# Attention products of all heads in whole float32, on row halves and column strips of TensorE

## The edit

All 32 heads keep whole float32 queries, keys, probabilities and values. The copies and subtractions that made high and low parts of them (`k_high`, `q_high`, `k_low`, `q_low`, `v_residue`, `v_last`, `low_part`) and their loads are gone. Two heads are loaded side by side, one on partitions 0 to 63, the other on 64 to 127, and a step now handles one query tile of both heads. Their scores go to two different PSUM banks. From step 23 on, and in steps 9 and 17, the scores of all steps use the same two banks. Value products are done in four strips of 32 output rows. Global scores use tiles of 64 rows and 32 columns, and global bursts all wait for the row maxima of the steps before.

```diff
             def scores(s):
-                m, u = divmod(s, 2)
...
-                if s >= 2:
-                    pe.wait_ge(bias_ok, 2 * (s - 1))
+                p, t = divmod(s, QT)
+                if t == 0:
+                    pe.wait_ge(kq_in[p % SLOTS], kq_loads(p))
+                if score_before(s) >= 0:
+                    pe.wait_ge(bias_ok, 2 * (score_before(s) + 1))
...
                 for j in range(2):
...
-                    for part in (k_hi, k_lo):
-                        last = mm(s_ps[:, s % 2, 256 * j:256 * (j + 1)], q_st[m % QSLOTS][:, P * t:P * (t + 1)],
-                                  part[m % KSLOTS][:, 160 * t:160 * t + 256],
-                                  j == 0 and part is k_hi, j == 1 and part is k_lo)
+                    k, q, _ = of_head(2 * p + j)
+                    last = mm(s_bank(s, j), q[:, P * t:P * (t + 1)], k[:, 160 * t:160 * t + 256], True, True)

             def global_scores(G):
...
-                for hh in range(GH):
-                    m = GH * G + hh
-                    for part in (k_hi, k_lo):
-                        for c in range(2):
-                            last = mm(g_ps(G)[:, c, 0:320], qg_st[m % HEADS][:, :],
-                                      part[m % KSLOTS][:, 64 + 320 * c:384 + 320 * c],
-                                      hh == 0 and part is k_hi, hh == GH - 1 and part is k_lo)
+                pe.wait_ge(bias_ok, 16 * (G + 1))
+
+                for i in range(2):
+                    for hh in range(GH):
+                        k, _, qg = of_head(GH * G + hh)
+                        c = (i + hh) % 2
+                        last = mm(g_ps(G)[SG * hh:SG * (hh + 1), c, 0:320], qg, k[:, 64 + 320 * c:384 + 320 * c],
+                                  True, True)

             def values(gp):
...
                 for j in range(2):
-                    t = 2 * u + j
+                    at = DV * (2 * (t % 2) + j)
                     for c, vc in ((0, t), (1, QT + t)):
...
-                        for n, (pp, vn) in enumerate(PARTS):
-                            last = mm(bank[:, DV * t:DV * (t + 1)],
-                                      (p_hi, p_lo)[pp][slot][:, P * (2 * j + c):P * (2 * j + c + 1)],
-                                      vp[vn][:, DV * vc:DV * (vc + 1)], c == 0 and n == 0, c == 1 and n == 4)
+                        for w in range(4):
+                            rows, col = slice(32 * w, 32 * (w + 1)), P * (2 * j + c) + 32 * w
+                            last = mm(bank[rows, at:at + DV], probs[slot][:, col:col + 32],
+                                      vv[p % SLOTS][:, j, DV * vc:DV * (vc + 1)], c == 0, c == 1)
```

More of the change, by code:

```diff
@@ L13 @@
 KW = 23 * SG
-KQW = KW + SL + SG
+QZ = KW + SL
+HEADW = QZ + SG
 GH = 4
 NHEADS = BATCH * HEADS
-NF = 12
-QZ = KW + SL
-HEADW = QZ + P
 NGROUPS = NHEADS // GH
 PAIRS = 2 * NHEADS
+TWOS = NHEADS // 2
 KT = DM // P
@@ L30 @@
 MASKED = -1.0e9
-KSLOTS, QSLOTS, VSLOTS, PSLOTS, HSLOTS = 6, 3, 7, 4, 3
+SLOTS, PSLOTS, HSLOTS = 4, 4, 3
 U0 = 23
@@ L96 @@
 T_LAST_U1 = max(k for k in range(len(T_SEQ)) if T_BANK[k] == 1)
-def stays_whole(use):
-    return use[0] == "T" and use[1] < 2 * NF or use[0] in ("G0", "G1") and GH * use[1] < NF
-LOWS = [sum(not stays_whole(use) for use in T_SEQ[:k + 1]) for k in range(len(T_SEQ))]
+LOWS = [sum(use[0] in ("LN", "Y") for use in T_SEQ[:k + 1]) for k in range(len(T_SEQ))]
+def score_bank(s):
+    return int(s < U0 and s % 2 == 1 and s not in (9, 17))
+def score_before(s):
+    return max([j for j in range(s) if score_bank(j) == score_bank(s)], default=-1)
+LAST_Y_SCORE = max(s for s in range(PAIRS) if score_bank(s) == 1)
 P_SEQ = [use for use in T_SEQ if use[0] in ("T", "G0", "G1")]
@@ L167, with attention_mlp @@
 W_BEFORE = [max([i for i in range(j) if W_SLOT[i] == W_SLOT[j]], default=-1) for j in range(24)]
-def attention_mlp(nc, kq2, kqT, vx, wall, gln, convw, ident, maskp, outT):
-    f32, f32r, f16, bf16 = mybir.dt.float32, mybir.dt.float32r, mybir.dt.float16, mybir.dt.bfloat16
+def attention_mlp(nc, kq2, vx, wall, gln, convw, ident, maskp, outT):
+    f32, f32r, bf16 = mybir.dt.float32, mybir.dt.float32r, mybir.dt.bfloat16
     ALU, ACT, AX = mybir.AluOpType, mybir.ActivationFunctionType, mybir.AxisListType
@@ L216, in attention_mlp @@
         a = ExitStack()
[L217 to L226, removed]
+        two = [sb(a, f"two{r}", [P, HEADW]) for r in range(SLOTS)]
+        vv = [sb(a, f"vv{r}", [P, 2, 8 * DV]) for r in range(SLOTS)]
         m_sb = [sb(a, f"m_sb{r}", [P, 512]) for r in range(2)]
@@ L229, in attention_mlp @@
         eg_sb = sb(a, "eg_sb", [P, 5 * P])
-        p_both = [sb(a, f"p_both{r}", [P, 512]) for r in range(PSLOTS)]
-        p_hi = [t[:, :].bitcast(f16)[:, 0:512] for t in p_both]
-        p_lo = [t[:, :].bitcast(f16)[:, 512:1024] for t in p_both]
+        probs = [sb(a, f"probs{r}", [P, 512]) for r in range(PSLOTS)]
         a.close()
@@ L275, in g_ps, with kq_loads @@
             return y_ps if G < 2 else s_ps
[L278 to L285, removed]
+        def of_head(m):
+            t = two[m // 2 % SLOTS][D * (m % 2):D * (m % 2 + 1), :]
+            return t[:, 0:KW], t[:, KW:QZ], t[:, QZ:HEADW]
+        def kq_loads(p):
+            return 16 * (p // SLOTS + 1 + (p % SLOTS == 0))
+        def s_bank(s, j):
+            return (y_ps if score_bank(s) else s_ps)[:, j, 0:256]
+        ones = probs[PSLOTS - 1][:, :].bitcast(bf16)[:, 0:512]
         ones_ok, ident_in = sem("ones_ok"), sem("ident_in")
         mask_in, const_in, const_ok = sem("mask_in"), sem("const_in"), sem("const_ok")
-        kq_in, kq1_in = [sem(f"kq_in{p}") for p in range(NF // 2)], sem("kq1_in")
         warm_ok = sem("warm_ok")
-        k_in = [sem(f"k_in{r}") for r in range(2)]
-        q_in = [sem(f"q_in{r}") for r in range(2)]
-        v_in = [sem(f"v_in{r}") for r in range(VSLOTS)]
+        kq_in = [sem(f"kq_in{r}") for r in range(SLOTS)]
+        v_in = [sem(f"v_in{r}") for r in range(SLOTS)]
         w_in = [sem(f"w_in{r}") for r in range(3)]
-        khi_ok, qhi_ok, qghi_ok = sem("khi_ok"), sem("qhi_ok"), sem("qghi_ok")
-        klo_ok, qlo_ok, qglo_ok = sem("klo_ok"), sem("qlo_ok"), sem("qglo_ok")
-        vres_ok, vend_ok = sem("vres_ok"), sem("vend_ok")
         s_ok, bias_ok, exp_ok = sem("s_ok"), sem("bias_ok"), sem("exp_ok")
@@ L318, in attention_mlp @@
         oe_ok, out_out = sem("oe_ok"), sem("out_out")
[L320 to L328, removed]
         def x_chunk(n):
@@ L363, in load_two, with load_v, v_load_step @@
             def load_two(p):
[L364 to L388, removed]
+                if p >= SLOTS:
+                    sp.wait_ge(gs_ok, (p - SLOTS) // 2 + 1)
+                sp.dma_start(two[p % SLOTS][:, :], kq2[p]).then_inc(kq_in[p % SLOTS], 16)
+            def load_v(p):
+                if p >= SLOTS:
+                    sp.wait_ge(pv_ok, V_IDX[("G", (p - SLOTS) // 2)] + 1)
+                sp.dma_start(vv[p % SLOTS][:, :, :], vx[2 * p:2 * p + 2].rearrange("h p c -> p h c")
+                             ).then_inc(v_in[p % SLOTS], 16)
+            def v_load_step(p):
+                return 4 * p - 6 if p < SLOTS else 8 * ((p - SLOTS) // 2) + 12
             def load_w(j):
@@ L490, in store_out @@
                         sp.dma_start(outT[b][:, m, CN * c:CN * (c + 1)], y_sb[:, m, :]).then_inc(out_out, 16)
-            sp.dma_start(two[0][0:D, 0:HEADW], kq2[0, 0:D]).then_inc(kq_in[0], 16)
-            sp.dma_start(two[0][D:P, 0:HEADW], kq2[0, D:P]).then_inc(kq1_in, 16)
+            sp.dma_start(two[0][0:D, :], kq2[0, 0:D]).then_inc(kq_in[0], 16)
             load_v(0)
             load_two(1)
-            for m in range(1, 3):
-                load_v(m)
+            load_v(1)
             sp.dma_start(g_sb[:, :], gln).then_inc(const_in, 16)
@@ L500, in _ @@
             for s in range(END):
-                for p in range(2, NF // 2):
+                for p in range(2, TWOS):
                     if 4 * p - 8 == s:
                         load_two(p)
[L504 to L511, removed]
+                    if v_load_step(p) == s:
+                        load_v(p)
                 for j in range(24):
@@ L559, in scores @@
+                if score_before(s) >= 0:
+                    pe.wait_ge(bias_ok, 2 * (score_before(s) + 1))
                 if s % 8 == 0 and s // 8 - 1 >= 2:
                     pe.wait_ge(gexp_ok, s // 8)
+                if s in (11, 19):
+                    pe.wait_ge(gexp_ok, s // 8)
                 for j in range(2):
-                    t = 2 * u + j
[L563 to L567, removed]
@@ L599, in read_from_bank @@
                 k = T_IDX[use]
-                if stays_whole(use):
+                if use[0] in ("LN", "Y"):
+                    pe.wait_ge(tlo_ok, LOWS[k])
+                else:
                     pe.wait_ge(thi_ok, k + 1)
-                else:
-                    pe.wait_ge(tlo_ok, LOWS[k])
             def transposed(use, blocks):
@@ L630, in extra_transposes @@
```

(130 more changed lines are left out.)

39 lines of the change are left out of this document (1 added, 38 removed).

## What the kernel has to compute

```python
# per head: 512 local rows, 32 global rows, depth 64
k_all = concatenate([k_g, k_l]); v_all = concatenate([v_g, v_l])
out_g = softmax(q_g @ k_all.T / 8) @ v_all               # 32 x 544
s_ll  = where(abs(i - j) <= 32, q_l @ k_l.T / 8, -1e9)   # band of 65
s_lg  = q_l @ k_g.T / 8
out_l = softmax(concatenate([s_lg, s_ll])) @ v_all
x = concatenate([out_g, out_l])                          # 544 rows, 512 wide
x = x + relu(layernorm(x) * g_ln @ w_ch1) @ w_ch2        # 512 -> 2048 -> 512
h = relu(x @ w_in)                                       # 512 -> 1024
out = (h * sigmoid(conv3(h))) @ w_out
```

## Baseline

| | |
|---|---|
| median of three runs | 772.27 us (772.0 to 772.67) |
| the profiled execution's own time / its span | 771.92 us / 770.1 us |
| TensorE busy over the span | 756.8 us, 98% |
| VectorE, ScalarE, GpSimd busy | 384.1, 323.4, 230.5 us |
| TensorE clock granted | full in all 40 slices |
| 40 to 80 us: TensorE, ScalarE, VectorE busy of 40 us | 38.28, 30.88, 25.28 us |
| 100 to 120 us: the same, of 20 us | 20.00, 11.94, 10.49 us |
| first part, start to start of the next block: whole float32 scores, value products, transposes | 1.06, 0.94, 0.44 us, 2.44 a step |
| ScalarE per attention step | two exponentials of 128x128 at 397 ns, two at 391 ns, one copy of 128x512 at about 550 ns |

### Profiler output for the unedited kernel

How to read it: one execution, slowest core, us unless ns; L and a number is a source line. 1 busy time by engine, 2 the same in 40 slices (tenths; PEclk the granted TensorE clock), 3 DMA queues, 4 the chain that set the end, 5 groups by cost and what they waited for, 6 DMA issues and landing times.

```text
span 770.1 us, 15545 instructions
## 1 busy us (share of the span) xinstructions
PE 756.8 (98%) x6022; PEld 687.9 (89%) x6022; DVE 384.1 (50%) x980; ACT 323.4 (42%) x818; POOL 230.5 (30%) x194
## 2 busy tenths in 40 slices
PE   9999999999999999999999999999989999999998
PEld 5777899889998898899989998888879999999997
DVE  4557565766575654522113122212256767766764
ACT  5778656565656542332222221101133334334333
POOL 0325543444444410232132521020202222222322
PEclk9999999999999999999999999999999999999999
DMA  9348743545247201452433584431534122120200
GB/s 325 107 169 253 204 128 95 168 140 178 64 145 215 73 29 59 126 174 96 133 129 109 164 255 155 125 125 55 163 95 133 38 80 88 59 88 31 88 30 30
DMA packets 89641, 94.81 MB, mean 123 GB/s; under 512 B 10208, under 2 KB 67808, under 8 KB 89568
## 3 DMA queue, kind: packets, MB, share of 16 engines
q1 hardware_dynamic: 89280, 93.55, 39.0%
q10 hardware_dynamic: 288, 0.26, 0.1%
HBM read 64.17 MB, written 29.62 MB: 122 GB/s over the span
## 4 chain that ended last, share of the span: by engine, by line
PE 90%; ACT 4%; DVE 3%; issue 2%; POOL 0%; ACTq 0%; DVEq 0%
PE u_ps L548 36%; PE y_ps L548 26%; PE s_ps L548 18%; PE t_ps L610 5%; PE o_ps L548 5%; DVE ln_n L902 1%; ACT e_sb L1030 1%; ACT p_both L1057 1%; ACT e_sb L1033 1%; PE u_ps L610 1%; DVE m_sb L815 0%; DVE gmax L822 0%; ACT xn L1073 0%; DVE p_both L830 0%; ACT kk L1012 0%
## 5 line engine op out<-in xcount | busy, mean ns | idle before, releaser
L924 DVE SCALAR_TENSOR_TENSOR hb<-u_ps,hb 128x384 fp32r<-128x384 f32 (+1 forms) x48 | 28.9, 602 | 176.0 <-ACT hb L1101 176.0
L1222 POOL TENSOR_TENSOR hb<-gated,hb 128x272 fp32r<-128x272 f32 x64 | 54.8, 858 | 156.2 <-ACT hb L1131 156.2
L548 PE MATMUL u_ps<-xc,w_hi 128*128 128x274 f32 x512 | 100.2, 290 | 0.0
L1101 ACT ACTIVATE hb<-u_ps 128x384 fp32r<-128x384 f32 (+1 forms) x48 | 25.3, 527 | 175.5 <-PE u_ps L548 175.5
L941 DVE SCALAR_TENSOR_TENSOR conv_h<-relu_h,conv_sb,conv_h 128x272 f32<-128x272 f32 x128 | 88.8, 693 | 4.6
L1207 POOL TENSOR_TENSOR w_lo<-w_raw,w_hi 128x1024 fp32r<-128x1024 f32 x22 | 53.4, 2426 | 120.6 <-ACT w_hi L1091 120.6
L548 PE MATMUL u_ps<-xn,w_hi 128*128 128x256 f32 x448 | 86.3, 291 | 0.1
L548 PEld LDWEIGHTS u_ps<-xc,w_hi 128*128 128x128 f32 x512 | 81.5, 190 | 0.2
L1117 ACT ACTIVATE relu_h<-u_ps 128x274 f32<-128x274 f32 x64 | 25.7, 401 | 122.0 <-PE u_ps L548 122.0
L548 PE MATMUL u_ps<-xc,w_lo 128*128 128x274 f32 x256 | 74.5, 291 | 0.0
L548 PE MATMUL u_ps<-xb,w_hi 128*128 128x384 f32 (+1 forms) x256 | 72.1, 363 | 0.0
(11 more groups left out here) (126 smaller groups left out, 1836.8 us busy)
## 6 DMA issues: line engine op xcount, KB each, us to landing
w_raw<-in_wall SPq DMA_DIRECT2D x22, 512.0 KB, 3.6
xc<-y_parts SPq DMA_DIRECT2D x8, 1092.0 KB, 6.0
v_raw<-in_vx SPq DMA_DIRECT2D x32, 260.0 KB, 3.9
y_parts<-yT SPq DMA_DIRECT2D x16, 512.0 KB, 3.5
k_raw<-in_kqT SPq DMA_DIRECT2D x40, 184.0 KB, 3.1
xn_parts<-xn SPq DMA_DIRECT2D x14, 512.0 KB, 4.0
xb<-xn_parts SPq DMA_DIRECT2D x14, 512.0 KB, 6.4
q_raw<-in_kqT SPq DMA_DIRECT2D x40, 136.0 KB, 2.8
```

The source lines that it names most:

```text
L548: return nc.tensor.matmul(out, lhsT, rhs, start=start, stop=stop)
L924: v.scalar_tensor_tensor(out=lo, in0=u_ps[n % 2][:, 0:width], scalar=0.0, in1=hi.bitcast(f32), op0=ALU.max, op1=ALU.subtract).then_inc(hlo ...
L1101: nc.scalar.activation(h_parts(n)[0], u_ps[n % 2][:, 0:width], ACT.Relu).then_inc(hhi_ok, 1)
L1222: g.tensor_tensor(hb[sc % HSLOTS][:, 1, 0:CN], gated[sc % 2][:, :], hb[sc % HSLOTS][:, 0, 0:CN].bitcast(f32), ALU.subtract).then_inc(clo_o ...
```

## A guess before measuring

The prediction took TensorE, busy for 98% of the span, to bound the kernel. Its terms, 12 - 7 - 1 - 3 - 6 - 4, came to about -9 us, so 763 us, range 748 to 781.

## Measured

Change in run time: -1.2%.

The changed kernel takes 763.08 us, median of four executions (761.15 to 763.71), against 772.47 us before: a ratio of 0.9875, 95% interval 0.9861 to 0.9889, so 9.4 us or 1.2% faster. The profiled execution took 762.49 us, its span 760.7 us.

What follows compares the result with a forecast made beforehand.

Steps and rivals of the forecast that it cites:

- both parts of the sum: Attention-only first 23 steps, forecast to win 10 us, and the steps from 23 on, forecast 1 us more in all.
- The later part adds about as much as it gives back: From step 23 on: 12 us added by plain steps, against 7, 1 and 3 us given back.
- 0.3 us more per step from step 23 on: Value and score products together in 40 steps with feed-forward work: 0.3 us added a step, 12 us in all.
- dropped waits: TensorE's waits on the low parts of the probabilities go away, giving back about 3 us.
- the six bursts of global scores: Six later global score bursts, on four tiles at once, take about 1.2 us, not 2.35, giving back 7 us.
- bursts of global values: Five global value bursts in the later part give back 1 us.
- What scores and values cost in the later part: Steps with feed-forward work: values 0.77 us, 0.14 more; scores about 0.53 plus one switch, 0.16 more.
- one change of form of 0.1 us: Entering or leaving strips costs about 0.1 us; one such switch counted at the scores, two at the values.
- Row halves overlap: Scores of two heads on two row halves overlap as strips do, taking about 0.53 us plus one switch.
- The rival for a slower kernel: Row halves do not overlap: scores 1.06 us, 0.43 more in 40 steps, about 785 us; slower had chance 0.23.
- ScalarE needs 2.15 us a step, so only 0.25 us a step is won early: First 23 steps: TensorE would need 1.9 us, ScalarE about 2.15, so about 0.25 us a step won, 6 us.
- The forecast total for the first part, 10 us: First 23 steps: 6 us from plain steps, some 4 us more from two shorter bursts and the dropped preparation.

## Looking back

### Why the prediction was right, and where its parts were not

**The main cause of the measured outcome.** The kernel is 9.4 us faster because TensorE is the engine that sets the pace and its first 23 steps, in which every head was already in whole float32, got shorter: a plain step (score block to score block) fell from 2.48 to 1.81 us, and the first feed-forward product starts at 63.7 us in place of 73.5. Two things shorten them. Scores of two heads run at the same time on two halves of the array's rows (0.63 us in place of 1.06), and value products run on four column strips (0.59 us in place of 0.94, of which 0.10 is paid again in the change between full width and strips). With both heads put on one row half the score block went back to 1.05 us and the kernel to 783.57 us, slower than before the change. With value products at full width the plain step took 2.07 us and the kernel 769.33 us. The forecast was 763 us and the time 763.08 us. That it came so close is luck: both parts of the sum hold errors that cancel.

**The later part adds about as much as it gives back: right.** The forecast had 0.3 us more per step from step 23 on, 12 us in all, against 11 us from shorter bursts and dropped waits: 1 us more in all. Measured was 0.7 us more. The pieces: a plain step grew by 0.40 us, not 0.3, about 16 us over 40 steps. Against that stand the six bursts of global scores, 1.21 us in place of 2.35. A step with one was 2.8 to 3.0 us longer than a plain step and is 1.4 to 1.6 us longer now, which gives 8.5 us and not 7: it also has fewer changes between full width and strips or row halves to pay. TensorE's idle time between 80 and 280 us fell by 3.4 us, where about 3 had been forecast for the dropped waits. Four bursts of global values went from 0.95 to 0.71 us (the first of the five was on float32 strips already), 1 us as forecast. The value products of the first four of these steps, which were at full width in float32 before (0.80 us), give about 1 us that was not forecast. That adds up to about 2 us more where 0.7 was measured; some 1.5 us are not accounted for.

**What scores and values cost in the later part: mis-sized for the scores.** The prediction took half of 1.06 us, 0.53, for the two row halves and allowed one change of form of 0.1 us at the scores and two at the values. The score block took 0.63 us, so the two halves overlap, but not fully. A change of form here is one from products on the full array to strips or row halves, or back. The traces show four places in a step where starts move apart: 0.08 us ahead of the scores, 0.06 behind the transposes that follow them, 0.09 ahead of the strips and 0.03 behind. With value products at full width the last two went away (0.21 to 0.13 and 0.35 to 0.31 us); the first two had no run of their own. For values the forecast was 0.14 us more a step and the traces give 0.08; for scores it was 0.16 more and they give 0.30. The Trainium skill (TensorEngine Tiling (Array Packing), Key Properties) says that changing the tiling mode drains TensorE and that different tiles run in parallel. This case agrees with both: an average change costs about 0.06 us here, though no trace shows the drain itself, and two row halves take 0.63 us against 1.05 on one.

**Row halves overlap: right.** The rival for a slower kernel said that they would not, because a float32 product is two records in order, and that the time would be about 785 us. The profile before showed only column strips overlapping (40 records in 0.71 us), no row halves, so this was an inference. The run with both heads on one row half, with the same records, settles it: the block took 1.05 us in place of 0.63, and the kernel 20.5 us more. That run stayed at full clock (0.999 to 1.0), so the overlap is worth somewhat more than that.

**"ScalarE needs 2.15 us a step, so only 0.25 us a step is won early": wrong.** This is the step that failed. The prediction had ScalarE, and not TensorE, bound the first part, by adding up the mean lengths of four exponentials and a copy. In ScalarE's timeline of the changed kernel they start closer together than they are long:

```profile
34.66 0.56 ACT L952 COPY probs<-u_ps 128x512 f32<-128x512 f32 x1
35.13 0.40 ACT L926 ACTIVATE e_sb<-m_sb,nbias 128x128 f32<-128x128 f32 x1
35.43 0.39 ACT L929 ACTIVATE e_sb<-m_sb,nbias 128x128 f32<-128x128 f32 x1
35.72 0.39 ACT L926 ACTIVATE e_sb<-m_sb,nbias 128x128 f32<-128x128 f32 x1
36.02 0.39 ACT L929 ACTIVATE e_sb<-m_sb,nbias 128x128 f32<-128x128 f32 x1
36.33 0.58 ACT L952 COPY probs<-t_ps 128x512 f32<-128x512 f32 x1
```

A 0.39 us exponential is followed by the next after 0.29 to 0.31 us, and the five take 1.67 us from copy to copy, not 2.15. The Trainium skill (ScalarE: Activation LUTs, What ACT_TABLE_LOAD costs) gives an overlap of about 93 ns for back-to-back activations; the trace agrees with about 100 ns. So a plain step was still bounded by TensorE (1.81 us) and won 0.67 us, which over 23 steps with two shorter bursts would be 17.7 us. Only 9.8 came of it. TensorE's waits in this part rose from 2.0 to 6.0 us: 3.2 us for ScalarE right after the bursts, when global exponentials and weight copies of 1.03 us pile up, and 2.8 for VectorE; 0.8 us more went to the identity matrix that the transposes need, which landed at 9.1 us in place of 5.7. Blocks that ran in the two stretches of low clock took 3.0 us more than at full clock. With eight weight copies moved from ScalarE to GpSimd the kernel took 758.89 us, 4.2 less, and the waits on ScalarE fell from 3.2 to 1.3 us. But all waits of this part fell by 0.5 us only, and the clock stayed full nearly to the end of it, so how much of the 4.2 us ScalarE had held back stays open; between executions at full clock the difference was 2.2 to 2.7 us. The forecast total for the first part, 10 us, was right by two errors that cancel, which is luck: too little won per plain step, nothing given back.

**Not foreseen: the clock.** It was full throughout the profiled execution before. It was not so in every one: of nine more executions of the kernel before, four had a mean clock of 0.997 or 0.998. Of the four of the changed kernel three had 0.993 to 0.996. Ten dummy products in two of TensorE's gaps left the time at 762.12 us, within the spread. The falls follow gaps, but the same gaps of 0.64 and 0.93 us were followed by a fall once and not another time in one execution; what decides it stays open.

### What to carry to other kernels

When a head or block has half the contraction depth, put two on the two row halves (here with outputs in different PSUM banks; one bank was not tried): the pair took 0.63 us where both on one half took 1.05. But each change between such products and full-width ones costs some 0.06 us, so it pays most where such blocks follow each other. Take an engine's capacity from the distance between starts in a dense stretch of its timeline, never from the sum of mean lengths. And when the pacing engine gets faster in one part, look at the steps in which the others have extra work; that is where part of the gain is given back. Moving that work to an idle engine can shorten those waits, but look at what TensorE waits for next: here 1.9 us less for ScalarE came with 1.4 us more for VectorE.

### What the runs showed of the hardware that was not expected

- Four column strips of 32 with float32 operands carry 32 records of 65 columns in 0.59 us; the same products at full width, 8 records, take 0.81 us between feed-forward products and 0.94 between float32 attention blocks.
- Sixteen records on tiles of 64 rows by 32 columns with 320 columns each take 1.21 us; the full-width float32 burst with zero-padded queries, eight records, took 2.36 us.
- The granted clock fell between 47 and 51 us and again between 57 and 61 us of the changed kernel, after TensorE had waited 1.57 and 1.62 us in two gaps each. Inside them a value block took 1.03 us in place of 0.59, a ratio of 1.75, somewhat short of the 2 between the clock's levels of 2.4 and 1.2 GHz. It is not the same in every execution: of the four of the changed kernel one had a mean clock of 1.0 and took 761.15 us, one 0.993 and 763.71 us. The same pair of gaps that came before the first fall (0.64 and 0.93 us) also stood between 25.9 and 28.1 us, and the clock stayed full. Two gaps of 1.02 and 1.61 us were followed by a fall with the copies on GpSimd and by none with the dummy products. So the gaps alone did not decide it.
- ScalarE's exponentials of 128x128, 0.39 us long each, started 0.29 to 0.31 us apart.
